# Attention, routed experts and a channel mix on one core: when expert weights are split, by which engine, and where the gate logits stand in TensorE's program

### Which function is being tuned?

```python
# 1. attention: 96 local keys and 8 global keys per query, with a distance bias
a = softmax(scale * q @ k.T + bias, masked)          # (2, 8, 768, 768)
x = (a @ v) with heads side by side                  # (2, 768, 512)
# 2. experts: each token keeps the expert of the token before, or takes a fresh one
logits = x @ w_gate
local_gate = sigmoid(x @ w_local)
e = argmax(logits[s]) if s == 0 or local_gate[s] < 0.5 else prev_e
p = softmax(logits[s])
y[s] = p[e] * (relu(x[s] @ w1[e]) @ w2[e])
# 3. channel mix
xk = mu_k * y + (1 - mu_k) * y_prev
xr = mu_r * y + (1 - mu_r) * y_prev
out = sigmoid(xr @ w_r) * (relu(xk @ w_k) ** 2 @ w_v)
```

### What was edited?

The split of the next expert gets a step of its own choice, `due_at`: at the earliest the first tile of the present expert, at least two tiles after the split before where that is possible, at the latest the last tile of the present expert. The split of the second expert ahead of the loop is gone; it falls into a tile of the first expert. VectorE makes all low parts, GpSimd none. The shares for the gains (`spread` 2 to 4) go from GpSimd to VectorE, and the clearing of `y_out` to an earlier place. The picks are made four tiles at a time. TensorE's logits stage stands in both branches of the attention, with its first gate product ahead of the last transposes, and VectorE's three copies of `xt` too. The pick of the last rows is made between the twelfth tile and the rest, and the split of `w_r` moves into the first chunk of the mix.

```diff
-        X_BY_DVE = (8, 10)
+        X_BY_DVE = (6, 8, 10)
...
 pool, in the loop over the tiles
-                    split_one(POOL_PIECES[0])
-                    next_x()
-                    split_one(POOL_PIECES[1])
...
 act, ahead of the loop
+            set_x_hi(0)
             act.wait_ge(routing_done, 1)
-            split_hi(1, range(FIRST_SPLIT), 32)
-            set_x_hi(0)
-            split_hi(1, range(FIRST_SPLIT, PIECES), 32)
...
 act, in the first chunk of the mix
+                    if first and 3 <= f < 3 + WR_PIECES:
...
+                        nc.scalar.activation(wr_hi[:, piece(f - 3)], wr_raw[:, piece(f - 3)], ACT.Copy).then_inc(wr_hi_set, 1)
...
 vector
-            for j in range(NT):
-                ts(pick[:, j, :], slot_iota, slot_at[:, 0, j:j + 1], None, ALU.is_equal).then_inc(picks_set, 1)
+            PICKS = NT // 3
+            for j in range(0, NT, PICKS):
+                tt(pick[:, j:j + PICKS, :], slot_iota.rearrange("p (o t) -> p o t", o=1).to_broadcast([P, PICKS, P]),
+                   slot_at[:, 0, j:j + PICKS].rearrange("p (j o) -> p j o", o=1).to_broadcast([P, PICKS, P]), ALU.is_equal).then_inc(picks_set, PICKS)
...
+            ahead(stt(out=due_from, in0=e_iota, scalar=-float(SPLIT_EVERY), in1=r_start, op0=ALU.mult, op1=ALU.add))
+            link(stt(out=due_to, in0=e_iota, scalar=-float(SPLIT_EVERY), in1=r_cum, op0=ALU.mult, op1=ALU.add))
+            link(ts(due_to, due_to, -1.0, None, ALU.add))
+            link(nc.vector.tensor_tensor_scan(due_at, due_from, due_to, -float(STEPS * SPLIT_EVERY), ALU.max, ALU.min))
+            link(stt(out=due_at, in0=e_iota, scalar=float(SPLIT_EVERY), in1=due_at, op0=ALU.mult, op1=ALU.add))
...
+            for w in range(3):
+                tt(spread[:, 2 + w, :, :], in_tile, tok_parts[:, w, :].rearrange("p (j o) -> p j o", o=1).to_broadcast([P, NT, MAPS]), ALU.mult).then_inc(shares_set, 1)
             nc.vector.sem_inc(routing_done, 1)
...
-            split_lo(1, range(FIRST_SPLIT), None)
             set_x_lo(0)
             dve.wait_ge(gain_done, 1)
             nc.vector.tensor_copy(gains[:, :], gain_bank).then_inc(gain_set, 1)
-            split_lo(1, range(FIRST_SPLIT, PIECES), None)
...
-            over_list(dve, tiles, list_tile)
+            over_list(dve, tiles, list_tile, pick_last)
...
 tensor
+            def logits():
+                pe.wait_ge(small_in, 64)
+                gate(0)
+                pe.wait_ge(scores_biased, HP * UNITS)
+                for j in range(len(EARLY_X), NT):
+                    turn_x(j)
+                gate(1)
...
             with pe.If(fits == 1):
                 window_pass()
+                logits()
```

More of the change, by code:

```diff
@@ L174, in attention_moe_mix @@
         r_stepe = part(STEPS + 1)
-        r_next = part(STEPS + 1)
+        r_due = part(STEPS)
+        due_from = part(E)
+        due_to = part(E)
+        due_at = part(E)
         r_past = part(STEPS)
@@ L406, in load_piece, with over_list @@
                                    w2_v[e, :, f:f + 2, :].rearrange("o p c d -> p (o c) d")).then_inc(w_in[n], 16)
-        def over_list(engine, tiles, list_tile):
+        def over_list(engine, tiles, list_tile, midway=None):
             with engine.Fori(0, NT) as t:
                 list_tile(t)
+            if midway is not None:
+                midway()
             middle = (NT + STEPS + 1) // 2
@@ L416, in over_list @@
                         list_tile(t)
-        FIRST_SPLIT = 2
-        POOL_PIECES = (1, 5)
+        SPLIT_EVERY = 2
         def unit(c):
@@ L466, in x_bank @@
         def x_bank(j):
-            if j < 5:
+            if j < len(EARLY_X):
                 return bank_t[:, 0, :]
-            return (bank_t[:, 1, :], bank_b[:, 0, :], bank_b[:, 1, :], bank_t[:, 0, :])[(j - 5) % 4]
+            return (bank_t[:, 0, :], bank_t[:, 1, :], bank_b[:, 0, :], bank_b[:, 1, :])[j % 4]
         def x_before(j):
-            return j - 1 if 1 <= j < 5 else {8: 4, 9: 5, 10: 6, 11: 7}.get(j)
+            return j - 1 if 1 <= j <= len(EARLY_X) else {8: 4, 9: 5, 10: 6, 11: 7}.get(j)
         def gate_bank(g):
@@ L673, in _ @@
                            allow_small_or_imprecise_dtypes=True).then_inc(iotas_done, 1)
+            nc.gpsimd.memset(y_out, 0.0).then_inc(out_cleared, 1)
             nc.gpsimd.memset(first_tok, 0.0).then_inc(iotas_done, 1)
@@ L695, in _ @@
                                         in_offset=bass.IndirectOffsetOnAxis(ap=rows_i[:, t + 1:t + 2].bitcast(U32), axis=0)).then_inc(x_in_got, 16)
[L696 to L700, removed]
             pool.wait_ge(zero_filled, 16)
@@ L718, in list_tile @@
             def list_tile(t):
-                mode = pool.value_load(step_mode[0:1, bass.ds(t, 1)], min_val=0, max_val=3)
-                def next_x():
+                slot = pool.value_load(step_slot[0:1, bass.ds(t, 1)], min_val=0, max_val=2)
+                with pool.If(slot < 2):
+                    store_y(t)
                     pool.wait_ge(xin_turned, t + 2)
@@ L963, in chunk_mix, with chunk @@
                         prev(n + 2)
-            def chunk(c, last):
+            def chunk(c, first, last):
                 for f in range(FK + 1):
+                    if first and 3 <= f < 3 + WR_PIECES:
+                        if f == 3:
+                            act.wait_ge(wr_in, 16)
+                            for n in range(W1_PIECES):
+                                act.wait_ge(w_split[n], E + 1)
+                        nc.scalar.activation(wr_hi[:, piece(f - 3)], wr_raw[:, piece(f - 3)], ACT.Copy).then_inc(wr_hi_set, 1)
                     if f == 2 and not last:
@@ L988, in _ @@
             chunk_mix(0, True)
[L989 to L993, removed]
             act.wait_ge(y_stored, tiles * 16 + 32)
             act.wait_ge(x_in_got, tiles * 16 + 32)
-            with act.Fori(0, CHUNKS - 1) as c:
-                chunk(c, False)
-            chunk(CHUNKS - 1, True)
+            chunk(0, True, False)
+            with act.Fori(1, CHUNKS - 1) as c:
+                chunk(c, False, False)
+            chunk(CHUNKS - 1, False, True)
         @block.vector
@@ L1084, in window_block, with set_xt @@
                 finish_block(q // BLOCKS, q % BLOCKS, base[0] + q // BLOCKS * (2 * BLOCKS))
+            def set_xt():
+                for j in X_BY_DVE:
+                    dve.wait_ge(x_turned, j + 1)
+                    nc.vector.tensor_copy(xt[:, j, :, :], x_bank(j).rearrange("p (d t) -> p d t", d=DK)).then_inc(xt_set[1], 1)
             def window_pass():
@@ L1133, in _ @@
                 window_pass()
+                set_xt()
             with dve.Else():
@@ L1150, in row @@
                 return a.rearrange("p (o e) -> p o e", o=1).to_broadcast([P, NT, E])
-            for j in X_BY_DVE:
-                dve.wait_ge(x_turned, j + 1)
-                nc.vector.tensor_copy(xt[:, j, :, :], x_bank(j).rearrange("p (d t) -> p d t", d=DK)).then_inc(xt_set[1], 1)
             ahead(nc.vector.memset(rows_e[0:NT, :], 0.0))
@@ L1246, in _ @@
             link(nc.vector.reduce_sum(r_stepe, r_step, AX_X))
+            dve.wait_ge(map_done, 1)
+            nc.vector.tensor_copy(rows_i[:, 1:1 + MAPS], map_bank).then_inc(map_set, 1)
+            ahead(stt(out=due_from, in0=e_iota, scalar=-float(SPLIT_EVERY), in1=r_start, op0=ALU.mult, op1=ALU.add))
[3 more added lines that the diff above has]
+            link(stt(out=due_at, in0=e_iota, scalar=float(SPLIT_EVERY), in1=due_at, op0=ALU.mult, op1=ALU.add))
+            link(tt(r_step[:, 0:STEPS, :], t_iota[:, 0:STEPS].rearrange("p (t o) -> p t o", o=1).to_broadcast([P, STEPS, E]),
+                    due_at.rearrange("p (o e) -> p o e", o=1).to_broadcast([P, STEPS, E]), ALU.is_equal))
+            ahead(nc.vector.reduce_sum(r_due, r_step[:, 0:STEPS, :], AX_X))
+            ahead(ts(r_past, r_stepe[:, 0:STEPS], float(E), None, ALU.is_ge))
+            ahead(nc.vector.tensor_copy(step_e[:, :], r_stepe[:, 0:STEPS]))
+            link(ts(step_mode[:, :], r_stepe[:, 0:STEPS], 1.0, None, ALU.add))
+            ahead(ts(step_slot[:, :], step_e[:, :], 1, None, ALU.bitwise_and))
+            link(ts(step_mode[:, :], step_mode[:, :], 1, None, ALU.bitwise_and))
+            ahead(stt(out=step_slot[:, :], in0=r_past, scalar=2.0, in1=step_slot[:, :], op0=ALU.mult, op1=ALU.add))
+            link(stt(out=step_mode[:, :], in0=step_mode[:, :], scalar=1.0, in1=r_due, op0=ALU.add, op1=ALU.mult))
+            link(stt(out=step_mode[:, :], in0=r_past, scalar=3.0, in1=step_mode[:, :], op0=ALU.mult, op1=ALU.add))
+            nc.vector.sem_inc(steps_set, 1)
             link(nc.vector.tensor_copy(tok_parts[:, 0, :], tok_p[:, :]))
@@ L1272, in split_lo @@
                 for n in ns:
-                    if n not in POOL_PIECES or before is None:
-                        dve.wait_ge(w_hi_split, n + 1 if before is None else before + (n + 1))
```

(77 more changed lines are left out.)

### Where does the old version spend its time?

One profiled execution on the slowest core, in us unless ns is written; L12 is line 12 of the kernel. 1 busy time (PEld: TensorE's weight loads), 2 busy tenths in 40 slices (PEclk: granted clock), 3 DMA queues, 4 the chain that ended last, 5 costly groups with the idle time before them and its releaser, 6 DMA issues.

```text
span 562.2 us, 9218 instructions
## 1 busy us (share of the span) xinstructions
PE 520.2 (93%) x2898; PEld 435.8 (78%) x2899; DVE 341.0 (61%) x630; ACT 259.0 (46%) x547; POOL 194.7 (35%) x216
## 2 busy tenths in 40 slices
PE   8799999987569999999989989978999999999997
PEld 7587888874457888787867867856988988988986
DVE  3378777753883224755784883288438648638781
ACT  3475766633052225462762862477443443433320
POOL 6146002520051114544663772260414414314400
PEclk9799999998679999999999999997999999999999
DMA  9977645861046112837595696120100300300101
GB/s 161 256 184 165 132 109 164 280 239 63 1 143 232 56 37 80 298 137 250 180 322 207 218 322 253 49 94 2 56 1 0 112 0 0 112 0 1 57 2 56
DMA packets 71859, 70.72 MB, mean 126 GB/s; under 512 B 51008, under 2 KB 51024, under 8 KB 71824
## 3 DMA queue, kind: packets, MB, share of 16 engines
q1 hardware_dynamic: 66016, 54.80, 32.2%
q0 software_dynamic: 3824, 12.35, 6.3%
q10 hardware_dynamic: 1984, 3.15, 1.8%
HBM read 58.74 MB, written 11.54 MB: 125 GB/s over the span
## 4 chain that ended last, share of the span: by engine, by line
PE 70%; DVE 14%; ACT 6%; issue 5%; SPq 2%; DMA 1%; DVEq 1%; ACTq 0%
DVE w_lo L1275 7%; PE bank_a L1627 7%; PE bank_a L1629 7%; PE bank_a L1628 7%; PE bank_c L1627 5%; PE bank_c L1629 5%; PE bank_c L1628 5%; PE bank_b L1629 4%; PE bank_b L1627 4%; PE bank_b L1628 4%; PE bank_b L1480 4%; ACT w_hi L887 4%; PE bank_c L1494 3%; PE bank_c L1493 3%; PE bank_t L1470 2%
## 5 line engine op out<-in xcount | busy, mean ns | idle before, releaser
L1275 DVE TENSOR_TENSOR w_lo<-mix_w,w_hi 128x1024 fp32r<-128x1024 f32 x50 | 81.2, 1669 | 2.6 <-ACT w_hi L887 2.6
L887 ACT ACTIVATE w_hi<-mix_w 128x1024 fp32r<-128x1024 f32 x64 | 64.6, 1054 | 28.9 <-DVEq L1268 21.1
L807 ACT ACTIVATE region<-region,neg_max 128x256 f32<-128x256 f32 (+1 forms) x96 | 46.3, 483 | 35.2 <-DVE neg_max L1056 35.1
L1627 PE MATMUL bank_c<-w_hi,hid_hi 128*128 128x512 f32 x128 | 52.8, 412 | 3.0 <-DVE hid_lo L1292 3.0
L1627 PE MATMUL bank_a<-w_hi,xe_hi 128*128 128x512 f32 x128 | 52.6, 411 | 3.1 <-DVE xe_lo L1279 3.1
L1629 PE MATMUL bank_a<-w_hi,xe_lo 128*128 128x512 f32 x128 | 51.0, 398 | 0.0
L1628 PE MATMUL bank_a<-w_lo,xe_hi 128*128 128x512 f32 x128 | 50.8, 397 | 0.0
L1080 DVE COPY region<-bank_b 128x512 f32<-128x512 f32 (+1 forms) x48 | 30.9, 645 | 32.6 <-PE bank_b L1480 30.6
L1629 PE MATMUL bank_c<-w_hi,hid_lo 128*128 128x512 f32 x128 | 50.0, 391 | 0.0
L1628 PE MATMUL bank_c<-w_lo,hid_hi 128*128 128x512 f32 x128 | 49.9, 390 | 0.0
L772 POOL TENSOR_TENSOR region<-region 128x384 f32<-128x384 f32 x32 | 28.0, 876 | 62.6 <-ACT region L974 56.9
(11 more groups left out here) (292 smaller groups left out, 1263.1 us busy)
## 6 DMA issues: line engine op xcount, KB each, us to landing
mix_w<-in_moe_w SPq DMA_DIRECT2D x64, 512.0 KB, 5.1
region<-in_q SPq DMA_DIRECT2D x16, 192.0 KB, 3.6
region<-in_k SPq DMA_DIRECT2D x16, 192.0 KB, 4.0
region<-in_v SPq DMA_DIRECT2D x16, 192.0 KB, 2.9
x_rows<-x_tok POOLq DMA_DIRECT2D x4, 768.0 KB, 5.7
out<-region SPq DMA_DIRECT2D x12, 256.0 KB, 2.1
region<-y_tokens ACTq DMA_DIRECT2D x9, 256.0 KB, 2.9
mix_w<-in_moe_w_k SPq DMA_DIRECT2D x4, 512.0 KB, 5.1
```

The costliest lines, as they stand in the source:

```text
L807: nc.scalar.activation(src, src, ACT.Exp, bias=neg_max[:, c:c + 1], scale=-1.0, accum_out=row_sum[:, c:c + 1]).then_inc(probs_ready, 1)
L887: nc.scalar.activation(w_hi[s][:, piece(n)], raw[:, piece(n)], ACT.Copy).then_inc(w_hi_split, 1)
L1275: tt(w_lo[s][:, piece(n)], raw[:, piece(n)], w_hi[s][:, piece(n)], ALU.subtract).then_inc(w_split[n], 1)
L1627: mm(out, lhs[0], rhs[0], start=first, stop=False)
```

### What were the times without the change?

| what | value |
|---|---|
| device time, median of 3 runs | 560.8 us |
| the profiled execution's own time | 563.88 us |
| its span | 562.2 us |
| TensorE busy | 520.2 us (93%) |
| VectorE busy | 341.0 us (61%) |
| ScalarE busy | 259.0 us (46%) |
| GpSimd busy | 194.7 us (35%) |
| chain of work that ended last, by engine | TensorE 70%, VectorE 14%, ScalarE 6%, issue 5% |
| low parts `w_lo` on VectorE (L1275), 50 of them | 81.2 us, mean 1.669 us |
| low parts `w_lo` on GpSimd (L740), 14 of them | 41.4 us, mean 2.956 us |
| high parts `w_hi` on ScalarE (L887), 64 of them | 64.6 us, mean 1.054 us |

### What was expected?

TensorE was taken to bound the kernel except at a few places where it stands still; the terms 2 + 3.4 + 3.4 + 1 + 3.4 + 1.3 - 1 gave 13.5 us, so 547.3 us, range 542 to 553 us.

### What happened to the run time?

Faster: a run takes 3.2% less time than it did.

The kernel after took 543.62 us (median of 4 runs, 542.48 to 544.57), the one before 561.1 us beside it: a ratio of 0.9684, 95% interval 0.9656 to 0.9712, or 17.5 us less. The profiled executions differ by more, spans of 562.2 and 540.8 us: the one of before took 563.88 us, 2.8 us over its median, the one of after 542.48 us, 1.1 us under its.

| stretch, up to | before, us | after, us | gained |
|---|---|---|---|
| last product of attention starts | 122.81 | 120.99 | 1.82 |
| VectorE's routing is under way (L1181, now L1159) | 138.46 | 131.76 | 4.88 |
| slot of each token known (L1238, now L1216) | 148.87 | 142.81 | -0.64 |
| list of tokens by slot is written (L1254, now L1229) | 154.38 | 146.71 | 1.61 |
| TensorE's first turn of tile 1 | 171.19 | 160.81 | 2.71 |

The account below looks back on a forecast made before the run.

Parts of the forecast that it names:

- Leaving the attention branch costs TensorE; 2 us are won: Behind attention: TensorE stands 1.63 us at the branch's end; logits inside, first gate product filling a wait, win 2 us.
- VectorE, still splitting the second expert, holds up the first tile by 3.4 us: Start of expert stage: 18 products of 0.23 us would bring the first turn at 167.8, not 171.19; 3.4 us to win.
- Back-to-back splits stall by 3.4 us, and spacing them wins that: Three tiles around the first back-to-back splits take 40.5 us instead of 37.1; the new rule parts them, winning 3.4 us.
- Quicker low parts without GpSimd give back 1 us in the whole loop: Expert loop: other splits delay a tile by 0.2 to 0.5 us, about 1 us in all, given back without GpSimd.
- Tiles 12 and 13 stay neighbours and stall as before: Expert loop: the new rule still splits in tiles 12 and 13, so they stall as before; no gain counted.
- At the end the early pick takes 3.4 us of wait away and the moved split of w_r 1.3 us: After the expert tiles: TensorE's waits of 3.4 us for the last pick and 1.3 us for ScalarE go away.
- VectorE's added work costs 1 us: Before the first tile: shares and split rule, some 15 small VectorE operations, partly paid by grouped picks, lose 1 us.
- The rival of the prediction: Eight split tiles: VectorE falls behind 1.5 us in each, added routing costs 5 us more: 564 us; chance of slower 0.03.

### Why was the prediction right?

It gave 547.3 us, 542 to 553 us; the kernel took 543.62 us, 3.7 us less and inside the range. The largest cause of the gain of 17.5 us is that GpSimd makes no low parts in the expert loop any more: with its two of eight put back alone the kernel took 549.83 us, a ratio of 0.9811 against 0.9684, 7.1 us. With the splits in the last tiles as well, the same two cost 7.4 us. The place of the logits is worth 4.8 us (547.3 us with them behind the branch again, 0.9769) and the choice of the split tiles 3.6 us (546.25 us with the splits in the last tiles again, 0.9748). Each of these is uncertain by 3 us, so that their order is not certain.

The prediction had the places of the gain right, sized most terms too low, and put the largest cause, GpSimd, at 1 us. In the traces the stretches gave 4.2 us after the attention (forecast 2), 1.6 us up to the token list (forecast a loss of 1), 2.7 us up to the first tile (3.4), 5.4 us in the 16 tiles (4.4) and 5.6 us behind them (4.7), 19.6 us in all against 13.5. (The profiled executions overstate the gain; the medians give 17.5 us.) That the total stayed inside the range is in part luck: no term allowed for GpSimd's 7.1 us, part of which the terms for the pair of splits and the first tile held without naming it.

- *Leaving the attention branch costs TensorE; 2 us are won.* The mechanism was right and the size too small. With the logits put back behind the branch alone, TensorE pauses 2.95 us, and the 8 transposes that follow the first gate product take 1.97 us instead of 1.09 us, since the granted clock was at its lower level there (0.50 from 126 to 128 us; in the kernel before from 126 to 131 us). The stretch gained 4.88 us and gave 0.64 us back right behind it; 0.65 us of it are the new order and not the place. The Trainium skill, "Runtime: NRT & Kernel Launch", section "Instruction fetch mechanics", says that a taken branch to code outside the window that is loaded makes the engine wait for its instructions. By that rule, the traces agree as far as the place goes: the pause stands just behind the branch; that it is instruction loading was not measured.
- *VectorE, still splitting the second expert, holds up the first tile by 3.4 us.* Mis-sized, and by a misread clock. The step took 18 products at 0.23 us each and found a gap up to the first turn. VectorE was indeed busy with the split until its relu at 170.45 us, but the products ran at a clock of 0.50 from 163 to 169 us, 0.43 us each, and the last one started at 170.28 us, so that TensorE waited 0.51 us for VectorE. From the first product to the first turn it took 7.49 us before and 5.83 us after, and 7.21 us with the split of the second expert ahead of the loop put back alone. The traces show 2.7 us gained from the written token list to the first turn; of these 1.5 us come back with that split. For the other 1.2 us the traces show a cause that the prediction hadn't: an operation on 19 numbers on the way to the first tile took 3.04 us on VectorE, beside GpSimd's multiplications for the gains, and 0.17 us when VectorE made these itself. This was not tried alone.
- *Back-to-back splits stall by 3.4 us, and spacing them wins that.* Right as far as it goes. The two tiles took 28.15 us and take 24.59 us. With the old split tiles and GpSimd's low parts put back they take 28.14 us, with GpSimd's low parts but spaced splits 25.23 us, with the old split tiles but all low parts on VectorE 25.80 us. So spacing alone wins 2.9 of the 3.6 us; but without GpSimd two splits in a row cost only 1.2 us. What makes the stall long is that GpSimd's low parts lengthen VectorE's just where no plain tile lies between. (A plain tile was taken as 12.4 us and takes 12.27 us.)
- *Quicker low parts without GpSimd give back 1 us in the whole loop.* This is the step that was furthest off. With GpSimd's low parts put back alone every split tile took 0.6 us longer, 4.7 us over the eight of them in the trace, and the whole kernel 7.1 us.
- *Tiles 12 and 13 stay neighbours and stall as before.* They do stall, 2.75 us over two plain tiles against 3.6 us, but at another place: VectorE comes to tile 13's relu after 2.19 us of issue, where its loop over 12 tiles ends. Before, the same loop ended there too, but VectorE was busy with slow low parts up to 0.49 us ahead of that relu. That leaving the loop costs some 2 us is read from the traces and not shown; no run had that end of loop without two splits in a row around it.
- *At the end the early pick takes 3.4 us of wait away and the moved split of w_r 1.3 us.* The sum was right: with the splits in the last tiles and GpSimd's low parts put back, but these two edits kept, the stretch from tile 16 to the second chunk takes 44.72 us against 49.21 us, 4.5 us less. But the early pick was not the only thing that took the wait (3.12 us for TensorE) away. With the pick behind the loop again and all else as after, the kernel took 541.65 us, a ratio of 0.9607 (0.9544 to 0.9671), and the wait stayed away. Before, VectorE made low parts right up to the pick (369.46 to 376.19 us), as tile 16 had a split; the new rule splits in tile 15. So either edit alone is enough. The first chunk, where w_r was split, gained 1.53 us in the kernel after, and 0.8 to 2.1 us in the other six; this wasn't tried alone.
- *VectorE's added work costs 1 us.* Wrong in sign: the token list is written 1.61 us sooner after the slots are known, because the picks take 2.65 us instead of 3.12 us and five small operations moved behind it; the added ones run while TensorE waits for the gathered rows anyway. Read from the traces alone.

The rival of the prediction, a VectorE that falls behind by 1.5 us in each split tile, did not come: its low parts took 1.22 us each, more than the 1.1 us that were put, and yet the split tiles outside 12, 13 and 15 took 12.26 to 12.34 us.

The gains that were put back singly, 7.1, 4.8, 3.6 and 1.2 us by the ratios, come to 16.7 us of 17.5 us. With some 3 us of noise on each, the agreement is better than it needs to be. The profiled executions differ by 21.4 us; that of the kernel before took 2.8 us over its median and that of the kernel after 1.1 us under its. Two differences between these two traces can be seen. 1.8 us lie in the attention, where a small operation of VectorE took 2.15 us beside GpSimd and not 0.65 us. And neither met the lower clock behind tile 13, 1.6 us, that three of the seven traces with the new loop code show.

### What carries over to other kernels?

When two engines share a simple f32 subtraction, look at the spread of its durations on the faster engine: a longest of 3431 ns beside a median of 1218 ns says that the helper slows it. Whether it costs more than it takes over is seen in the sums, here 77.9 us for 48 beside the helper and 75.3 us for all 64 without. Look too for small operations on the way to the next stage that last as long as the helper's work beside them (3.04 us for 19 numbers). Before a gap is priced by the number of products times their usual time, read the granted clock of that very stretch. And a wait that names a small operation (a pick of 0.42 us) is a matter of what stood ahead of it on its engine; here moving either one was enough.

### What did the runs show of the hardware?

- Low parts of 128x1024 on VectorE took 1.21 to 1.23 us in the kernel after, and up to 3.43 us in the kernel before, where GpSimd did the same operation beside it. With GpSimd making 16, VectorE took 77.9 us for 48; without, 75.3 us for 64.
- Small operations met the same: 128x6 took 2.15 and 2.10 us when it began behind a low part of GpSimd (2.36 us), and 0.17 to 0.71 us in the six traces where it began ahead of it; 128x19 took 3.04 us beside GpSimd's multiplications and 0.17 us without.
- The end of a loop or branch showed as a pause that no wait explains: 2.95 us for TensorE behind the attention branch, 2.0 to 2.3 us for VectorE between its two loops over tiles in the seven traces with the new code. In the kernel before only 0.49 us stand at that second place, behind slow low parts.
- After nearly the same pause of TensorE, about 2.4 us, the granted clock stayed at 1.00 in one trace and fell to 0.50 for some 3 us in another of a kernel with the same code there, for 1.6 us; and it stayed at 1.00 behind a pause of 3.4 us in a third. Two profiles of the same code can differ by that.
